# One early difference of activations on GpSimd, another one a unit later on VectorE

**Trace summary.** The page is one execution under the profiler, slowest core; times in us unless marked ns, Lnnn a source line. Parts: engine busy times, 40 slices in busy tenths (PEclk is TensorE's granted clock), DMA queues, the critical chain, the costliest instruction groups (busy, mean ns, idle before and its releaser), DMA issues.

```text
span 1083.0 us, 18850 instructions
## 1 busy us (share of the span) xinstructions
PE 1059.8 (98%) x7196; PEld 1030.5 (95%) x7196; DVE 838.8 (77%) x1269; ACT 525.7 (49%) x863; POOL 118.3 (11%) x134
## 2 busy tenths in 40 slices
PE   8899989999999989999999999999999999999998
PEld 6788979999999989999999899999999999999998
DVE  6767698697698996958687799575798987768593
ACT  3545456565576744444444455242455544444441
POOL 0011241000024410000000251000125100000000
PEclk9999989999999999999999999999999999999999
DMA  8767636546258646161622453424468452525301
GB/s 215 215 193 202 199 125 182 151 132 181 98 173 279 201 136 230 58 207 53 204 77 74 155 188 122 164 97 173 141 214 261 146 190 88 205 88 187 105 30 44
DMA packets 91785, 167.41 MB, mean 155 GB/s; under 512 B 8656, under 2 KB 74192, under 8 KB 91184
## 3 DMA queue, kind: packets, MB, share of 16 engines
q1 hardware_dynamic: 87088, 149.42, 41.9%
q10 hardware_dynamic: 4608, 16.78, 4.8%
HBM read 103.25 MB, written 62.91 MB: 153 GB/s over the span
## 4 chain that ended last, share of the span: by engine, by line
PE 85%; DVE 10%; DMA 3%; issue 2%; ACT 1%; ACTq 0%; SPq 0%; DVEq 0%
PE ps L691 39%; PE ps L624 33%; PE ps L579 5%; PE ps L533 3%; PE ps L556 2%; DVE o L1049 2%; PE ps L545 2%; DMA w_raw<-in_w_up 2%; PE ps L563 1%; DVE s L1080 1%; DVE w_lo L1018 1%; DVE g L1087 1%; DVE o L1043 1%; DMA w_raw<-in_w_down 1%; DVE G L1057 0%
## 5 line engine op out<-in xcount | busy, mean ns | idle before, releaser
L691 PE MATMUL ps<-o,w_hi 128*128 128x384 f32 x1792 | 455.2, 334 | 4.1 <-issue 2.3
L624 PE MATMUL ps<-o,w_hi 128*128 128x384 f32 x1568 | 405.9, 340 | 5.8 <-DVE g L1007 2.8
L691 PEld LDWEIGHTS ps<-o,w_hi 128*128 128x128 f32 x1792 | 323.2, 188 | 5.7 <-issue 2.9
L691 PE MATMUL ps<-o,w_lo 128*128 128x384 f32 x896 | 299.3, 334 | 0.0
L624 PEld LDWEIGHTS ps<-o,w_hi 128*128 128x128 f32 x1568 | 284.0, 190 | 11.6 <-issue 6.6
L812 ACT CAST o<-G 128x768 fp32r<-128x768 f32 x224 | 186.2, 838 | 217.8 <-PE ps L691 174.1
L1049 DVE TENSOR_TENSOR o<-G,o 128x768 fp32r<-128x768 f32 x224 | 213.8, 969 | 98.0 <-ACT o L812 97.8
L624 PE MATMUL ps<-o,w_lo 128*128 128x384 f32 x784 | 264.1, 337 | 0.0
L691 PEld LDWEIGHTS ps<-o,w_lo 128*128 128x128 f32 x896 | 168.2, 188 | 0.0
L624 PEld LDWEIGHTS ps<-o,w_lo 128*128 128x128 f32 x784 | 148.8, 190 | 0.0
L1080 DVE TENSOR_TENSOR s<-s,ps 128x384 f32<-128x384 f32 x168 | 90.4, 550 | 57.2 <-PE ps L624 56.8
(11 more groups left out here) (70 smaller groups left out, 1026.6 us busy)
## 6 DMA issues: line engine op xcount, KB each, us to landing
g_dram<-g SPq DMA_DIRECT2D x256, 192.0 KB, 2.0
G<-g_dram SPq DMA_DIRECT2D x128, 384.0 KB, 4.5
qk<-in_qk_t SPq DMA_DIRECT2D x42, 330.0 KB
w_raw<-in_w_up ACTq DMA_DIRECT2D x16, 512.0 KB, 4.2
w_raw<-in_w_down ACTq DMA_DIRECT2D x16, 512.0 KB, 4.6
v_win<-in_v_w SPq DMA_DIRECT2D x42, 192.0 KB, 4.1
x<-d SPq DMA_DIRECT2D x16, 384.0 KB, 2.4
x<-x SPq DMA_DIRECT2D x4, 1536.0 KB, 6.8
```

Of the source, the lines that this page charges most:

```text
L624: last = nc.tensor.matmul(ps[:, u_bank(J, op), 0:TH], wt, ot, start=(n == 0 and op in (1, 2, 5)), stop=(n == 5), skip_group_check=True)
L691: last = nc.tensor.matmul(ps[:, banks.start + e, 0:TH], wt, ot, start=(fresh and c == 0 and i == 0), stop=(c == CH - 1 and i == 2), skip_g ...
```

**Starting point.**

- time, median of 3: 1083.67 us (1083.59 to 1086.41)
- profiled execution: 1084.84 us, its span 1083.0 us
- TensorE matmuls (PE): 1059.8 us busy, 98%
- VectorE (DVE): 838.8 us, 77%
- ScalarE (ACT): 525.7 us, 49%
- GpSimd (POOL): 118.3 us, 11%
- low parts of G, L1049, 224 times: 213.8 us, mean 969 ns

**Computes.**

```python
def _moe_ref(x, w_in, w_out):        # x 3072x512, w_in 512x2048, w_out 2048x512
    h = x @ w_in
    relu6 = np.clip(h + 3.0, 0.0, 6.0)
    g = h * relu6 / 6.0
    return (g @ w_out).astype(np.float32)

def _moe2_ref(x, w_in, w_out):
    h = x @ w_in
    g = np.maximum(0.01 * h, h)
    return (g @ w_out).astype(np.float32)

def reference(**kwargs):
    attn_out = _attn_ref(**attn_kwargs)     # 4 x 8 x 768 x 64
    x = np.ascontiguousarray(attn_out.transpose(0, 2, 1, 3)).reshape(B * S, H * D)
    x = _moe_ref(x=x, **moe_kwargs)
    return _moe2_ref(x=x, **moe2_kwargs)
```

**Patch.** In batch 0 of each down phase B-A is made by GpSimd, in the same place in G, after D-B of that unit and under a semaphore of its own; VectorE makes A+(D-B) of a unit once GpSimd has read A of it, which is one unit later in its program, the last one behind the first low part of product 6. The other batches are as before.

```diff
+        b_minus_a = sem("b_minus_a")
...
         def t_count_d(m, b, kind, u):
-            return T_BASE["D", m] + 16 * b + (12 + u if kind == 3 else 3 * u + kind) + 1
+            if b == 0:
+                return T_BASE["D", m] + {0: max(2 * u - 1, 0), 2: min(2 * u + 2, 7), 3: 8 + u}[kind] + 1
+            return T_BASE["D", m] + 16 * b - 4 + (12 + u if kind == 3 else 3 * u + kind) + 1
...
+            def first_differences(m):
+                for u in range(UNITS_PER):
+                    pool.wait_ge(t_made, t_count_d(m, 0, 0, u))
+                    pool.wait_ge(g_loaded[A_][u], 16 * (NB * m + 1))
+                    pool.wait_ge(g_loaded[B_][u], 16 * (NB * m + 1))
+                    nc.gpsimd.tensor_tensor(g_block(0, B_, u), g_block(0, B_, u), g_block(0, A_, u),
+                                            ALU.subtract).then_inc(b_minus_a, 1)
+
+            for m in range(2):
+                for n in range(2 * CH * m, 2 * CH * (m + 1)):
+                    chunk_sums(n)
+                first_differences(m)
...
-                if op in T_OF:
+                if op == 5 and b == 0:
+                    act.wait_ge(b_minus_a, UNITS_PER * m + u + 1)
+                elif op in T_OF:
                     act.wait_ge(t_made, t_count_d(m, b, T_OF[op], u))
...
                 elif kind == 2:
                     dve.wait_ge(t_made, t_count_d(m, b, 0, u))
+                    if b == 0:
+                        dve.wait_ge(b_minus_a, UNITS_PER * m + u + 1)
                     nc.vector.tensor_tensor(a, a, d, ALU.add).then_inc(t_made, 1)
...
                         if op == 3:
                             make_td(m, b, 0, u)
-                            make_td(m, b, 1, u)
-                            make_td(m, b, 2, u)
+                            if b:
+                                make_td(m, b, 1, u)
+                                make_td(m, b, 2, u)
+                            elif u:
+                                make_td(m, b, 2, u - 1)
+                        elif op == 6 and b == 0 and u == 0:
+                            make_td(m, b, 2, UNITS_PER - 1)
                         elif op == 7:
                             make_td(m, b, 3, u)
```

More of the change, by code:

```diff
@@ L220, in attention_mlp_mlp @@
         O_BASE = {("U", 0): -3, ("D", 0): 25, ("U", 1): 25 + ND, ("D", 1): 53 + ND}
-        T_BASE = {("U", 0): -4, ("D", 0): 12, ("U", 1): 76, ("D", 1): 92}
+        T_BASE = {("U", 0): -4, ("D", 0): 12, ("U", 1): 72, ("D", 1): 88}
         def u_count(m, J, op):
@@ L510, in _, with chunk_sums @@
                                     pattern=[[-1, P]], channel_multiplier=1).then_inc(ident_ready, 1)
-            for n in range(4 * CH):
+            def chunk_sums(n):
                 raw = w_raw[:, n % 2]
```

**Outcome.** Slower: a run takes 0.54% more time than it did.

The changed kernel takes 1,090.34 us (median of 10 runs, 1,088.26 to 1,095.7) against 1,083.97 us of the kernel before on the same chips (10 runs). The ratio is 1.0054, with a 95% interval from 1.0037 to 1.0070: slower by 4 to 7.6 us. Measured again beside other kernels on another chip the ratio was 1.0049 (1.0027 to 1.0070).

A forecast was written before the change was run, and what follows sets the result against it. TensorE, busy 98% of the span, was taken to bound the kernel. Later ends of the first-batch units in both down phases added 2.6 to 8 us, in the middle 5.1, giving 1,088.8 us, range 1,083.2 to 1,093.5 us.

The forecast's parts named there:

- TensorE waits for VectorE in the first batch of the down phases: First batch, either down phase: VectorE's four operations take 3.5 us a unit against TensorE's 2.1; removing all idle time gives 1,079.6 us.
- A GpSimd difference takes 2.8 to 4.0 us: First batch of either down phase: estimated time of one 768-column difference on GpSimd while VectorE also reads SBUF.
- VectorE runs at half speed meanwhile: During each GpSimd difference, VectorE at half speed loses 1.4 to 2.0 us a unit and saves 0.87 us.
- VectorE also waits for GpSimd's results: First batch: VectorE waits for each GpSimd difference before making the third difference; no separate size given.
- The four units end 1.3 to 4 us later in either phase: First batch: four units end 1.3 to 4 us later, and the next product's low part moves by as much.
- the sum: Both down phases together: plus 2.6 to 8 us, in the middle plus 5.1 us, so 1,088.8 us.
- The strongest way to the other side: First batch: partial VectorE slowdown, unit 2.8 us not 3.5, kernel 1,080.5 us; no own chance (faster by over 0.3%: 0.09).

**Why the prediction was right.**

The prediction was slower by 5.1 us (0.5%), at 1,088.8 us; measured were 1,090.34 us, ratio 1.0054. It holds in direction and in its main point, that a difference on GpSimd costs VectorE more than it takes off it. How the two engines get in each other's way it had wrong, and the size came out in part by luck.

The main cause: while GpSimd reads SBUF for its difference, VectorE's next operation with two SBUF inputs does not move. It took 2.60 us in place of 0.95, so each difference given to GpSimd cost VectorE 1.65 us and saved it 0.87 us. With four equal subtractions put on GpSimd in the kernel before, in the same place and with nothing taken from VectorE and no wait of VectorE on them, the kernel took 1,101.64 us, ratio 1.0151; with memsets in their place, which read nothing, 1,085.34 us against 1,085.37 us of before. The GpSimd load alone makes a loss, and it needs GpSimd's reads.

Point by point:

- TensorE waits for VectorE in the first batch of the down phases, for 4.1 us in all, and no more than that could be won by taking work off VectorE: right. With B-A left out altogether the idle time was 0.0 us and the ratio 0.9969, some 3.4 us.
- A GpSimd difference takes 2.8 to 4.0 us: too high, 2.47 to 2.50 us were recorded in all eight cases.
- VectorE runs at half speed meanwhile, so a difference costs it 1.4 to 2.0 us and saves 0.87 us: the price is right, 1.65 us, the picture is not. The one that comes later stands still for the rest of the other's operation and then runs at full speed (390.41 us, GpSimd's end, plus 0.81 us is 391.22 us, VectorE's). Half speed during the 2.49 us that GpSimd's operation really took would have given 1.25 us. The price came out because a duration that was too long made up for a rate of loss that was too small: that is luck.
- VectorE also waits for GpSimd's results: no such wait is in the trace. VectorE is kept out for as long as GpSimd works, so by the time it comes to the third difference GpSimd has long been done.
- The four units end 1.3 to 4 us later in either phase: right by the measure, but not what its own terms give. Four times the price less the saving is 2.1 to 4.5 us a phase, 4.2 to 9 us in all, in the middle 6.6 us and not 5.1. From VectorE's first D-B to the end of product 6 on TensorE it took 22.68 us before in both phases, and 25.65 and 26.54 us after.
- Three terms weren't in the sum. The later place of the third difference is a gain by itself: with it alone, all differences on VectorE, this stretch was 0.88 and 0.83 us shorter and the ratio 0.9982. GpSimd's sums of weights for the next phase, pushed behind its differences, kept VectorE out as well in the first phase; that phase lost 0.71 us more than the second when the clock was held up in both, in a wait that only it has; that these sums are the cause is read from the traces, no run moved them alone. And TensorE's clock fell behind the longer waits, to 0.57 and 0.66 of full speed over 4 us, which is a time at its level of 1.2 GHz in place of 2.4. With needless matmuls in the gaps the granted clock stayed at 1.00 and the stretch of the second phase was 24.96 us in place of 26.54. Whether the median pays for it could not be shown: on one chip the two kernels took 1,087.17 and 1,087.19 us.
- At full clock the account closes: four times 1.65 less 0.87 us, less 0.87 us for the new order, is 2.25 us a phase, and 2.28 us were measured in the second phase and 2.99 us in the first, which is 2.28 and the 0.71 put down to the weights. Together 5.3 us. That this is so near the 5.1 us predicted is luck too: the terms left out and the slip in the sum offset each other.
- The strongest way to the other side, a partial slowdown that leaves 2.8 us a unit, did not come. The unit took 4.26 us (from the operation at 388.62 to the one at 392.88), which is three operations of 0.87 us and one wait of 1.65.

The change in one down phase alone cost about the same in either: ratios 1.0032 and 1.0033.

**What to carry to other kernels.**

Before an elementwise operation with two SBUF inputs goes to GpSimd to relieve VectorE, look in the trace for a VectorE operation that is long only beside GpSimd: that length less its normal one is the price, and here, at 1.65 us against 0.87, it was twice the saving. See also what the new operation pushes back in GpSimd's own program: here it moved sums of weights by about 20 us, to where VectorE was late. Look at the order on the busy engine first: with the same differences behind the low parts that TensorE wants sooner, VectorE alone made this kernel 0.37% faster (ratio 0.9963), as much as leaving the operation out (0.9969). And an engine's slack elsewhere doesn't make such a load free: in the third batch, where TensorE had never waited, four GpSimd subtractions a phase, added to the kernel before, still cost 5.6 us.

**What was not expected of the hardware.**

- The blocking goes by whole instructions and not by elements. A VectorE operation that had begun 0.16 us before GpSimd's kept its 0.95 us, the next one waited 1.65 us. GpSimd waits as well: its 256-column sums, 0.74 us when VectorE was idle, took 1.45 us among VectorE's operations (399 to 403 us in the changed kernel). The turns need not alternate: in the run with memsets one such sum is recorded for 3.80 us (from 395.99), while three of VectorE's low parts ran one after another in 2.68 us, as fast as alone, and it ended only beside an operation of VectorE that has its second input in PSUM. Why VectorE kept the turn there is open.
- Behind a wait of 1.87 us, with a shorter one ahead of it, TensorE's matmuls ran at the lower clock for most of one unit (396.2 to 399.3 us), and with the change in this phase alone, behind a wait of 1.88 us, for most of two. In the second phase waits of 1.37 and 1.92 us brought a fall, and waits of 1.29 and 1.92 us, with the change in that phase alone, brought none. The Trainium skill, in "TensorE: Matmul & The Clock Gate", section "Part 1: The HAM clock gate (the "warmup" mystery)", says that the gate's window runs free of the kernel, so that the point of change varies; that executions with all but the same waits differ agrees with it. If it falls ahead of a wait that comes anyway, little or nothing is lost: in the first phase of the changed kernel the stretch was 25.65 us with the fall and 25.67 us with the clock held up.
